# A gated scan, token mixer and two MLPs on one core: output passes in halves, and a new weave of attention and MLP steps

**Profiler page.** How to read it: one execution, slowest core, us unless ns; L and a number is a source line. 1 busy time by engine, 2 the same in 40 slices (tenths; PEclk the granted TensorE clock), 3 DMA queues, 4 the chain that set the end, 5 groups by cost and what they waited for, 6 DMA issues and landing times.

```text
span 968.3 us, 13819 instructions
## 1 busy us (share of the span) xinstructions
PE 886.5 (92%) x5600; PEld 868.4 (90%) x5600; DVE 469.7 (49%) x821; ACT 414.9 (43%) x767; POOL 21.6 (2%) x39
## 2 busy tenths in 40 slices
PE   0768887899999999999999999899999999999998
PEld 0657777889999999989999999899999999999998
DVE  5866456656558557566665354425312322322121
ACT  6766356665655656646665332222211211211111
POOL 1000000000000000000000000000000000000000
PEclk9979897999999999999999999999999999999999
DMA  9826953434442544534436070000002002000000
GB/s 370 175 42 99 257 103 44 87 74 97 94 99 37 111 76 98 92 81 75 74 58 113 3 269 1 1 1 1 26 1 74 1 25 74 1 25 25 1 25 25
DMA packets 46834, 70.99 MB, mean 73 GB/s; under 512 B 5040, under 2 KB 38064, under 8 KB 46256
## 3 DMA queue, kind: packets, MB, share of 16 engines
q1 hardware_dynamic: 46768, 70.09, 31.2%
HBM read 42.86 MB, written 8.26 MB: 53 GB/s over the span
## 4 chain that ended last, share of the span: by engine, by line
PE 74%; DVE 11%; ACT 7%; DMA 4%; issue 2%; SPq 2%; DVEq 0%; ACTq 0%
PE bank L330 20%; PE bank L332 20%; PE bank L331 20%; PE bank L1229 3%; PE bank L1248 3%; DMA rows<-hats 3%; PE bank L1246 3%; PE bank L1220 2%; DMA x_u<-in_re_rows_dram 1%; PE bank L1259 1%; SPq L463 1%; ACT L594 1%; PE bank L1212 1%; DVE turned_x L1068 1%; PE bank L1314 1%
## 5 line engine op out<-in xcount | busy, mean ns | idle before, releaser
L984 DVE SCALAR_TENSOR_TENSOR hidden<-bank,hidden 128x384 fp32r<-128x384 f32 x192 | 106.9, 557 | 347.9 <-ACT hidden L693 347.8
L693 ACT ACTIVATE hidden<-bank 128x384 fp32r<-128x384 f32 x192 | 93.8, 488 | 347.8 <-PE bank L332 347.3
L330 PE MATMUL bank<-ch,hidden 128*128 128x384 f32 x576 | 198.5, 345 | 0.0
L332 PE MATMUL bank<-ch,hidden 128*128 128x384 f32 x576 | 194.1, 337 | 0.0
L331 PE MATMUL bank<-ch,hidden 128*128 128x384 f32 x576 | 193.9, 337 | 0.0
L330 PEld LDWEIGHTS bank<-ch,hidden 128*128 128x128 f32 x576 | 109.2, 190 | 0.4 <-issue 0.3
L331 PEld LDWEIGHTS bank<-ch,hidden 128*128 128x128 f32 x576 | 109.2, 190 | 0.0
L332 PEld LDWEIGHTS bank<-ch,hidden 128*128 128x128 f32 x576 | 109.0, 189 | 0.0
L330 PE MATMUL bank<-turned_x,ch 128*128 128x384 f32 x288 | 102.3, 355 | 1.9 <-DVE turned_x L1068 1.9
L332 PE MATMUL bank<-turned_x,ch 128*128 128x384 f32 x288 | 97.3, 338 | 0.0
L331 PE MATMUL bank<-turned_x,ch 128*128 128x384 f32 x288 | 97.2, 337 | 0.0
(11 more groups left out here) (165 smaller groups left out, 1555.0 us busy)
## 6 DMA issues: line engine op xcount, KB each, us to landing
rows<-hats SPq DMA_DIRECT2D x126, 128.5 KB, 4.6
a_t<-in_a_rows_dram SPq DMA_DIRECT2D x20, 384.0 KB, 4.0
qk_t<-in_qk_rows_dram SPq DMA_DIRECT2D x19, 384.0 KB, 5.6
v_t<-in_v_cols_dram SPq DMA_DIRECT2D x24, 192.0 KB, 4.1
plain_ch<-in_moe_w_ch_dram SPq DMA_DIRECT2D x6, 768.0 KB, 10.8
out_dram<-x_u SPq DMA_DIRECT2D x24, 192.0 KB, 2.0
x_kept_dram<-x_u SPq DMA_DIRECT2D x18, 192.0 KB, 3.2
x_u<-x_kept_dram SPq DMA_DIRECT2D x18, 192.0 KB, 3.2
```

The costliest lines, as they stand in the source:

```text
L330: nc.tensor.matmul(ps, lhs_h, rhs_h, start=first, stop=False, skip_group_check=True)
L332: return nc.tensor.matmul(ps, lhs_l, rhs_h, start=False, stop=final, skip_group_check=True)
L693: nc.scalar.activation(hid_h[:, m % NHID, :], hid_ps[m % 2][:, 0:HALF], ACT.Relu).then_inc(hidden_rounded, 1)
L984: nc.vector.scalar_tensor_tensor(out=hid_l[:, m % NHID, :], in0=hid_ps[m % 2][:, 0:HALF], scalar=0.0, in1=hid_h[:, m % NHID, :].bitcast(F3 ...
```

**Starting point.**

| | before |
|---|---|
| time, median of 3 runs | 973.42 us (971.75 to 978.96) |
| the profiled execution | 970.12 us, span 968.3 us |
| granted TensorE clock, mean | 0.981 |
| busy: TensorE, its weight load, VectorE, ScalarE | 886.5, 868.4, 469.7, 414.9 us |
| TensorE busy in 0 to 90, 90 to 170, 170 to 310 us | 48.13, 67.92, 130.36 us |
| TensorE busy in 350 to 490, 700 to 968 us | 135.41, 261.36 us |

**Computes.**

```python
# attention (gated scan), per batch and head
scale = np.minimum(mag, 0.999) / (mag + 1e-06)      # mag = |a|
for t in range(S):
    S_re, S_im = ar * S_re - ai * S_im + k[t] v[t]^T, ar * S_im + ai * S_re
    y[t] = q[t] @ S_re
...
x = y as (4, 768, 384)
h = np.maximum(x^T @ w_tok1, 0.0) @ w_tok2          # 768 -> 256 -> 768, over time
u = x + h^T
x2 = u + np.maximum(u @ w_ch1, 0.0) @ w_ch2         # 384 -> 1536 -> 384
xn = (x2 - mu) / np.sqrt(var + 1e-06) * g_ln
out = x2 + np.maximum(xn @ w2_ch1, 0.0) @ w2_ch2
```

**Patch.** The output products of a tile are made in two halves of 64 stationary columns, which write partitions 0 to 63 and 64 to 127 of the same PSUM tile; the filler matmuls inside `outputs` are gone. In the weave two MLP steps stand between the groups of attention work: turn k and scores in the first part, and both output parts with the chunk state in one piece after the third down step. VectorE masks a tile's scores before its share of the MLP step, ScalarE copies k before other work, and the output is copied to x before step 3. The high and low parts of x are made during the last slots of a batch (tiles 0, 2, 4 at slot 3 and 5, then the odd ones behind step 3 of the last slot), and the token mixer's first product takes the tiles in that order, with both halves of the result per tile. Work of unit 5 moves from the mixer of batch 0 into the slot behind it. Normalised x has a second buffer, so each half of a batch has its own.

```diff
@@ -112,6 +112,7 @@
         m_ctx = ExitStack()
         ch1b = alloc(m_ctx, "ch1b", [P, 2, CT * F], F32R)
         raw_ch2b = alloc(m_ctx, "raw_ch2b", [P, FT * C])
+        xn_second = alloc(m_ctx, "xn_second", [P, ST * C])
         m_ctx.close()
         plain_m_ctx = ExitStack()
         plain_ch1b = alloc(plain_m_ctx, "plain_ch1b", [P, 2, CT * F])
@@ -178,7 +179,7 @@
         u_h, u_l = (by_channel_tile(turned_x[:, i, :]) for i in range(2))
         tok_flat = tok[:, :, :].rearrange("p n c -> p (n c)")
         ub_h, ub_l = (by_channel_tile(tok_flat[:, i * COLS:(i + 1) * COLS]) for i in range(2))
-        xn = by_tile(plain_tok[:, :, :].rearrange("p n c -> p (n c)")[:, 2 * COLS:2 * COLS + ST * C])
+        xn = [by_tile(plain_tok[:, :, :].rearrange("p n c -> p (n c)")[:, 2 * COLS:2 * COLS + ST * C]), by_tile(xn_second[:, :])]
         tok1_h, tok1_l = (tok[:, i, :].rearrange("p (j r) -> p j r", j=NT) for i in range(2))
         tok2_h, tok2_l = (tok[:, 2 + i, :].rearrange("p (r t) -> p r t", r=RT) for i in range(2))
         hid_h, hid_l = (slots_of(hidden[:, i, :]) for i in range(2))
@@ -331,6 +332,13 @@
             nc.tensor.matmul(ps, lhs_h, rhs_l, start=False, stop=False, skip_group_check=True)
             return nc.tensor.matmul(ps, lhs_l, rhs_h, start=False, stop=final, skip_group_check=True)
 
+        def mix_order(b):
+            return (*range(0, NT, 2), *range(1, NT, 2)) if b else range(NT)
+
+        def splits_through(n):
+            b, j = divmod(n, NT)
+            return b * NT + list(mix_order(b)).index(j) + 1
+
         def links(n):
             return n // NT * (NT - 1) + n % NT
 
@@ -693,27 +701,40 @@
                 nc.scalar.activation(hid_h[:, m % NHID, :], hid_ps[m % 2][:, 0:HALF], ACT.Relu).then_inc(hidden_rounded, 1)
 
             def slot(n, step, slow):
+                b, j = divmod(n, NT)
                 step(0)
-                prepare(n + 1, round_turns)
                 keep_khat(n, 0)
-                step(1)
+                if j == ST:
+                    for i in range(0, ST, 2):
+                        round_x(b * NT + i)
+                if j == NT - 1:
+                    round_x(b * NT + j - 1)
+                if n == NT:
+                    round_piece(act, 5)
+                    growth(n + 1 - PAIRS)
+                    use_turns()
+                    angle(n + 1 - PAIRS)
+                    step(1)
+                    prepare(n + 1, round_turns)
+                else:
+                    prepare(n + 1, round_turns)
+                    step(1)
                 prepare(n + 1, sines)
                 keep_khat(n, 1)
                 prepare(n + 1, decays)
                 step(2)
                 use_logs()
-                prepare(n + 2, square, inverse_of_re)
+                prepare(n + 2, square, inverse_of_re, log_magnitude)
+                keep_x(n, slow)
                 step(3)
-                prepare(n + 2, log_magnitude)
-                keep_x(n, slow)
+                if j == NT - 1:
+                    for i in range(1, NT, 2):
+                        round_x(b * NT + i)
                 prepare(n + 2, growth)
                 use_turns()
                 prepare(n + 2, angle)
 
             def mix_tokens(b):
-                if b:
-                    for j in range(NT):
-                        round_x(b * NT + j)
                 for rt in range(RT):
                     act.wait_ge(tok1_done, b * RT + rt + 1)
                     nc.scalar.activation(r1_h[:, rt, :], r1_ps(b)[rt][:, 0:C], ACT.Relu).then_inc(tok_hidden_rounded, 1)
@@ -723,15 +744,10 @@
                     round_piece(act, 2)
                     inverse_of_re(5)
                     log_magnitude(5)
-                    round_piece(act, 5)
                 for i in range(2 * CT):
                     g, ct = divmod(i, CT)
                     act.wait_ge(u_turned, b * 2 * CT + i + 1)
                     nc.scalar.activation(u_h[:, ct, g * HALF:(g + 1) * HALF], turn_ps[i][:, 0:HALF], ACT.Copy).then_inc(u_rounded, 1)
-                if b == 0:
-                    growth(5)
-                    use_turns()
-                    angle(5)
 
             def log_variances(i, bs):
                 act.wait_ge(rstd_steps, 3 * i + 1)
@@ -956,7 +972,7 @@
 
             def rest_x(n):
                 b, j = divmod(n, NT)
-                dve.wait_ge(x_rounded, n + 1)
+                dve.wait_ge(x_rounded, splits_through(n))
                 nc.vector.tensor_tensor(xs_l[:, j, :], x_tile(b, j), xs_h[:, j, :].bitcast(F32), ALU.subtract).then_inc(x_split, 1)
 
             def prepare(n, *parts):
@@ -965,19 +981,34 @@
                         part(n - PAIRS)
 
             def slot(n, step):
-                step(0)
-                prepare(n + 1, turn_scan)
+                b, j = divmod(n, NT)
                 mask(n, 0)
+                if n == NT:
+                    step(0)
+                    rest_piece(dve, 5)
+                    mask(n, 1)
+                    prepare(n + 1, turn_scan, turns_wrapped)
+                else:
+                    prepare(n + 1, turn_scan)
+                    step(0)
+                    if j == ST:
+                        for i in range(0, ST, 2):
+                            rest_x(b * NT + i)
+                    if j == NT - 1:
+                        rest_x(b * NT + j - 1)
+                    prepare(n + 1, turns_wrapped)
+                    mask(n, 1)
                 step(1)
-                prepare(n + 1, turns_wrapped)
-                mask(n, 1)
-                prepare(n + 1, grown_qk)
+                prepare(n + 1, grown_qk, turn_hats)
+                prepare(n + 2, abs2)
                 step(2)
-                prepare(n + 1, turn_hats)
-                prepare(n + 2, abs2)
+                prepare(n + 2, ratio0, ratio_step)
+                add_state(n)
+                prepare(n + 2, log_sums)
                 step(3)
-                prepare(n + 2, ratio0, ratio_step, log_sums)
-                add_state(n)
+                if j == NT - 1:
+                    for i in range(1, NT, 2):
+                        rest_x(b * NT + i)
 
             def rest_hidden(m):
                 dve.wait_ge(hidden_rounded, m + 1)
@@ -1029,11 +1060,11 @@
                     dve.wait_ge(x2_kept, B * NT)
                 else:
                     dve.wait_ge(x2_loaded[kk % 2], 16 * NT * (1 + kk // 2) if kk % 2 == 0 else 16 * NT)
-                if kk or g:
-                    dve.wait_ge(xn_turned, kk * 2 * CT + g * CT)
+                if kk:
+                    dve.wait_ge(xn_turned, (kk - 1) * 2 * CT + (g + 1) * CT)
                 for st in range(ST):
                     j = g * ST + st
-                    nc.vector.tensor_scalar(xn[:, st, :], x_tile(kk, j), mean_var[:, b, 2 * j:2 * j + 1], rstd_all[:, b, j:j + 1],
+                    nc.vector.tensor_scalar(xn[g][:, st, :], x_tile(kk, j), mean_var[:, b, 2 * j:2 * j + 1], rstd_all[:, b, j:j + 1],
                                             ALU.subtract, ALU.mult).then_inc(xn_ready, 1)
 
             def rest_turned(kk, i):
@@ -1046,8 +1077,6 @@
 
             def mix_tokens(b):
                 if b:
-                    for j in range(NT):
-                        rest_x(b * NT + j)
                     add_u(2 * b - 1)
                 for rt in range(RT):
                     dve.wait_ge(tok_hidden_rounded, b * RT + rt + 1)
@@ -1069,7 +1098,6 @@
                 if b:
                     row_stats(2 * b - 1)
                 else:
-                    rest_piece(dve, 5)
                     log_sums(5)
 
             for part in (abs2, ratio0, ratio_step, log_sums):
@@ -1181,10 +1209,10 @@
                     if s == 8:
                         rstd(0, slice(0, B - 1))
                         normalise(0, 0)
+                    if s == 9:
+                        normalise(0, 1)
                     if 12 <= s < 18:
                         rest_turned(0, s - 12)
-                        if s == 14:
-                            normalise(0, 1)
                     if s == STEPS - 1:
                         rest_piece(dve, 2 + PER_MLP + CT)
                 else:
@@ -1195,12 +1223,10 @@
                     if kk == 0 and s == 4:
                         rstd(1, slice(B - 1, B))
                     if kk + 1 < B:
-                        if s == 5:
-                            normalise(kk + 1, 0)
+                        if s in (4, 5):
+                            normalise(kk + 1, s - 4)
                         if 7 <= s < 13:
                             rest_turned(kk + 1, s - 7)
-                            if s == 9:
-                                normalise(kk + 1, 1)
             add_x2(4 * B - 1)
 
         @block.tensor
@@ -1233,7 +1259,7 @@
             def v_head(n, h):
                 return v_t[:, n % 2, h * D:(h + 1) * D]
 
-            def outputs(n, part, busy=None):
+            def outputs(n, part):
                 if part == 0:
```

(34 more changed lines are left out.)

**Estimate beforehand.** From about 170 us on TensorE was taken to set the end, its output passes limited by loading stationary columns. 973 - 14 (halves) - 11 (waits) - 1 (shape changes) = 947 us; predicted 948, range 928 to 970.

**Outcome.** Faster: a run takes 5.9% less time than it did.

The changed kernel takes 916.98 us, median of 4 runs (914.96 to 917.68), beside 973.22 us of the kernel before on the same chip: a ratio of 0.9409, 95% interval 0.9375 to 0.9444.

A forecast was written before the change was run, and what follows sets the result against it.

The forecast's parts named there:

- the step that failed first: Output passes in the weave: 64-column halves overlap, saving 29 us at most; half of that credited, 14 us.
- full overlap: Output passes in the weave: halves overlap completely, saving 29 us at most; kernel about 932 us.
- The rival that half-width instructions would have a floor of 0.07 us: Output passes: 1056 instructions cost 16 us more, waits return 6, about 983 us; slower by over 1% given 0.07.
- a term put at nothing: First batch: the 24 fillers removed stood in a stage waiting for its chain; give nothing or cost a little clock.
- a term of its own beside the halves: TensorE's waits for normalised x, split x and k copies: second buffer, early split and new order remove about 11 of 19 us.
- changes of shape: Weave slots: outputs and chunk state now adjoin, so fewer shape changes give 1 to 2 us.
- no overlap: Output passes in the weave: halves run one after the other and win nothing; kernel about 961 us.

**Why the forecast was wrong: right terms, wrong sizes, and an order that decides whether they count.**

**The main cause.** The change made the kernel 56 us faster, 973 to 917, and 38 of them lie in the three woven stages, because two parts of it need each other there. The output products in halves of 64 columns overlap and take half the time of the engine, and the new order of the weave lets TensorE go on instead of waiting for what the shorter outputs bring forward. The woven stages lasted 428.4 us in the kernel before, 425.3 with the halves alone, 424.5 with everything but the halves (in one of the faster of its ten executions), and 390.4 with both. Of the whole kernel, measured again at 970.5 us, the halves alone took off 5 us (965.5), everything but the halves 10 us (960.8); halves, second buffer and fewer fillers in the old order took 951.8 us, and the new order on top of that took off the last 35 us. The forecast had about 20 us for the weave, nothing for batch 0 and 6.6 for the MLPs at the end; the profiled executions differ by 38.0, 7.2 and 7.5 us there.

**The halves: the step that failed first.** The forecast gave them 14 us, half of what full overlap would bring in the weave, without a row that says why half. The overlap is full, which in the forecast's own terms is 29 us. With both halves on the same 64 columns of the array, same count and order of instructions, the kernel took 952.1 us, and with the halves on different columns 918.4 us; in the profiled executions 30 us of that lie in the weave and 7 in batch 0. The timeline has four half-width instructions per 0.117 us where two full-width ones took 0.22 us, and a tile's outputs in the new order took 2.00 us where they took 3.50 at full width, 22.5 us over the 15 tiles that have both products. The reading that the pass is limited by loading its stationary columns fits: 128, 96 and 64 columns take 0.11, 0.08 and 0.058 us with the same 48 moving columns. The Trainium skill, "TensorEngine Tiling (Array Packing)", Key Properties, says that different tiles can load and multiply in parallel. The trace agrees: four instructions over two column tiles take what two on one tile take, 0.117 us. The same section says that a change of tiling mode drains the engine. The trace shows about 0.1 us more at each end of a half-width group, and the new order makes one group of a tile's outputs where there were two. The rival that half-width instructions would have a floor of 0.07 us fell with the 0.058 us.

**Batch 0: a term put at nothing.** The forecast counted the halves only in the weave, and said that the fillers that leave batch 0 give nothing. Batch 0 became 7 us shorter. Putting the fillers back costs 6 us of the whole (923.2 against 917.0). They hide the halves' gain: batch 0 lasted 139.5 us at full width with fillers, 139.8 with halves and fillers, 137.2 at full width without them, and 132.3 with halves and without fillers. That halves and fillers stand on one chain there, from the masked scores to the next tile's scores, is a reading of the order; the runs show only the times.

**The waits were taken as fixed.** The forecast read the waits of the kernel before from 170 us on, 19 us, and let the change take away 11 of them, as a term of its own beside the halves. Two things were wrong with that. The weave begins at 139.5 us, and between there and 170 us TensorE waited 6.1 us for a k copy and then made its matmuls at half clock for some 5 us. And shorter outputs bring TensorE sooner to the k copies, laid-out rows and split x: with the halves alone it was idle for 7.9 us more in the woven stages, and the clock fell there as well. Those stages together became 3 us shorter, where 30 full groups of outputs, each 0.63 us shorter, come to 19. The whole change has the new order too, so this did not make the forecast too low; it would have failed for the halves alone, where the forecast's term of 14 us met 5.

**The new order.** The forecast gave it about 12 us with the second buffer and the changes of shape. The buffer was sized rightly: the last stage is 392.9 us with it and 400.4 without, 7.5 us against 6.6 of waits. For the weave that leaves some 5 us of waits and changes of shape. At full width the woven stages got 3.9 us shorter, so the forecast's 961 us for no overlap met the 960.8 us of the run without halves, but by luck: idle time fell by 11.3 us, and the lower clock took most of it back. With halves the new order took 35 us off the woven stages, 19.5, 10.7 and 5.0 by stage. Idle time of TensorE is 17.8 us of that; the rest is the granted clock (0.93 and 0.98 to 0.99 and 1.00 in the first two stages) and fewer changes of shape, which were not parted from each other. The 6.1 us wait is gone, and the half clock behind it; the changed kernel runs at half clock for about 3 us at the head of that stage. Which single reordering does most was not tried.

**The clock was not in the sum.** The forecast spoke of it only for the fillers. With full-width outputs in the new order TensorE was busy for 6.00 of 6 us and yet granted 0.59 and 0.72 of its clock, in stretches that begin inside a piece of matmuls of 48 moving columns, 5 us long, and run past its end. Other pieces of the same make kept 1.00. With both halves on the same columns the pieces are longer, of twice as many instructions in the output products, and the same stretches held 1.00; that kernel was 9 us faster. So the halves also kept the new order from a cost that it has at full width. That is part of why everything but the halves gained only 10 us, of which 7.5 are the buffer. What in the full-width piece costs the clock stays open.

**What to carry to other kernels.**

If matmuls with few moving columns (48 here) start further apart the more stationary columns they have, their cost is the load. Splitting the stationary columns over two column tiles halved it here; check the pitch between starts, and not the durations. A shorter piece on the busiest engine is worth its size only if what it runs into next is ready: list the waits behind it, from the first instruction of the stage on, and move the copies and masks forward in the same change. Try such parts together before dropping one that shows little alone; here 5 and 10 us alone were 56 us together.

**What the runs showed of the hardware that was not expected.**

- Two 64-column halves that share all rows and differ only in columns and output partitions overlap fully, 0.117 us for four f32 instructions of 48 moving columns; on the same columns and partitions two take 0.117 us.
- A TensorE that is never idle can be put on its lower clock: 0.59 and 0.72 of full in two stretches of 6 us, which begin inside 5 us of matmuls of 48 moving columns on 128 and 96 stationary ones, while other pieces of the same make kept 1.00. With the outputs in 64-column instructions the same stretches held 1.00. The ten runs at full width spread from 954 to 966 us, with mean clocks of 0.969 to 0.953.
- A wait of 6.1 us for one copy stood next to 6 us at 0.50 of the clock, in the kernel before as with halves in the old order, so the wait cost more than its length.
